# Gram blocks through DRAM: a compact image of the diagonal blocks, written by eight transfers and read by one

## The chip, the cores and the metric

The program runs on one core of a Trainium2 chip. The metric is device time in microseconds (us) for one execution. Before the change the median of three runs is 1347.51 us (1347.42 to 1351.27).

## What is computed

Three layers run one after another in one program: a linear attention with a delta rule, a mixture of eight experts with two experts per token, and a dense feed-forward layer. Only the first is touched:

```python
k_n = k / (np.linalg.norm(k, axis=-1, keepdims=True) + 1e-06)
for t in range(S):                      # B, H, S, D = 4, 8, 768, 48
    kt, vt, bt = (k_n[:, :, t], v[:, :, t], beta[:, :, t, None])
    y[:, :, t] = np.einsum('bhd,bhde->bhe', q[:, :, t], state)
    v_old = np.einsum('bhde,bhd->bhe', state, kt)
    state = state + bt[:, :, :, None] * np.einsum('bhd,bhe->bhde', kt, vt - v_old)
```

## The kernel before

**Tiling.** The 768 time steps are cut into 12 chunks of C = 64. The 32 pairs of batch and head lie as two halves of 64 partitions with U = 16 units each, so a chunk's Gram matrices `k k^T` (64 x 64 per pair) form one tile `KK[x % 3]` of 128 partitions x 16 units x 64 columns. Within a chunk the recurrence is a triangular solve. It is done by blocks: the four 16 x 16 diagonal blocks of each Gram matrix (NBK = 4, BK = 16) are inverted by substitution, one small triangular problem per partition (`solve`, L283), and the inverses are merged to 64 x 64 by matrix multiplications (`merge_gram` L734, `merge_left` L744, `couple` L753).

**The way through DRAM.** The Gram tile has the time step of a chunk on its partitions. The solver wants one block per partition, `Ain` of 128 partitions x 16 x 16: partition 32 blk + 16 half + u. That transposition goes through DRAM. `gram_out` (L308) stores the whole of `KK` in `img_k`, by one transfer per half of 64 rows x 4 KB. `gram_blocks_in` (L313) picks the diagonal blocks out of it, by four transfers (one per block row), each 32 partitions x 16 runs of 16 numbers, that is 512 runs of 64 bytes. After the solve, `inverse_out` (L320) stores the result `F` (128 x 4 KB), and `inverse_half_in` (L273) reads it back in eight transfers, each of 512 runs of 64 or 128 bytes, into the tile `inv` that the merges use.

**Order.** The order is written out by hand, and semaphores hold it together. In the loop over `c` (L335), SyncE (SP) handles chunk x = c + 3 and chunk y = c + 2: wait for `kk_ready` (ScalarE's copy of the Gram matrices out of the accumulators, L480), `gram_out(x)`, wait for `kk_out` (both stores have landed, L343), `gram_blocks_in(x)`, wait for `solved` of y, `inverse_out(y)`, wait for `inv_out`, `inverse_blocks_in(y)`. SP issues in order, so every later step stands behind every earlier one. The solve of chunk 0 is VectorE's (L548), those of chunks 1 to 11 are GpSimd's (POOL, L412); each waits for `diag_in` of its chunk (L286). TensorE (PE) waits in `merge_gram(x)` for `inv_in` (L735). ScalarE issues the loads of k, v and q from chunk 2 or 3 on, and must find `KK[x % 3]` stored before it writes it again (`kk_out`, L477).

Of the kernel before, what the change touches and what calls it, by code (L numbers as in the profile page):

```python
# [22 lines left out]
F32 = mybir.dt.float32  # L23
# [7 lines left out]
P = 128  # L31
# [84 lines left out]
def attention(nc, dims_of, q, k, v, beta, gate, noise, img_k, img_i, xs, ys, xall, ident, rt, region_rows, raw, raw0_loaded, first_weights, scattered):  # L116
# [4 lines left out]
    C = 64  # L121
    NCH = S // C
    BP = B // 2
    U = BP * H
    HG = 2
    H4 = H // HG
    BK = 16
    NBK = C // BK
# [7 lines left out]
    with ExitStack() as ctx:  # L136
# [3 lines left out]
        def sem(name):  # L140
            return ctx.enter_context(nc.semaphore(name))
# [8 lines left out]
        KK = [sb(f"KK{i}", [P, U, C]) for i in range(3)]  # L150
# [22 lines left out]
        Ain = [sb(f"Ain{i}", [P, BK, BK]) for i in range(2)]  # L173
# [18 lines left out]
        diag_in = [sem(f"diag_in{i}") for i in range(2)]  # L192
# [4 lines left out]
        kk_out = sem("kk_out")  # L197
# [47 lines left out]
        def wait(eng, s, n):  # L245
            if n > 0:
                eng.wait_ge(s, n)
# [10 lines left out]
        def rows(half):  # L258
            return slice(C * half, C * half + C)
# [23 lines left out]
        def solve(eng, E_, x, step, at):  # L283

            A, f, fn = Ain[x % 2], F[x % 2][:, 0, :, 0:BK], F[x % 2][:, 1, :, 0:BK]
            eng.wait_ge(diag_in[x % 2], 16 * NBK * (x // 2 + 1))  # L286
            wait(eng, inv_out, 16 * (x - 1))
            E_.tensor_tensor(A[:, :, :], A[:, :, :], bneg[:, x, :].unsqueeze(2).to_broadcast([P, BK, BK]), ALU.mult).then_inc(step, 1)
            E_.tensor_tensor(f, id16[:, :, :], bs[:, x, :].unsqueeze(2).to_broadcast([P, BK, BK]), ALU.mult).then_inc(step, 1)
            pr_of = fprod[min(x, 1)]  # L290
            for j in range(BK - 1):
                kk, ii = j + 1, BK - 1 - j
                pr = pr_of[:, 0:kk * ii].rearrange("p (k i) -> p k i", i=ii)
                eng.wait_ge(step, at + 2 + 2 * j)
                E_.tensor_tensor(pr, A[:, j + 1:BK, j].unsqueeze(1).to_broadcast([P, kk, ii]),
                                 f[:, 0:kk, j].unsqueeze(2).to_broadcast([P, kk, ii]), ALU.mult).then_inc(step, 1)
                eng.wait_ge(step, at + 3 + 2 * j)
                E_.tensor_tensor(f[:, 0:kk, j + 1:BK], f[:, 0:kk, j + 1:BK], pr, ALU.add).then_inc(step, 1)
            eng.wait_ge(step, at + STEPS)
            if x > 0:  # L300
                wait(eng, solved, x)
            E_.tensor_copy(fn.rearrange("p t s -> p s t"), f).then_inc(solved, 1)
# [3 lines left out]
        @block.sync  # L306
        def _(sp):
            def gram_out(x):  # L308
                for half in range(2):
                    sp.dma_start(img_k[:, U * C * half:U * C * (half + 1)],  # L310
                                 KK[x % 3][rows(half), :, :].rearrange("p u t -> p (u t)")).then_inc(kk_out, 16)

            def gram_blocks_in(x):  # L313
                for blk in range(NBK):
                    pitch = img_k.shape[1]
                    sp.dma_start(Ain[x % 2][2 * U * blk:2 * U * blk + 2 * U, :, :],
                                 bass.AP(img_k.tensor, blk * (BK * pitch + BK), [[C, 2 * U], [pitch, BK], [1, BK]])
                                 ).then_inc(diag_in[x % 2], 16)

            def inverse_out(x):  # L320
                sp.dma_start(img_i, F[x % 2][:, :, :, :].rearrange("p m t s -> p (m t s)")).then_inc(inv_out, 16)

            def inverse_blocks_in(x):
                for half in range(1 if x == 0 else 2):
                    inverse_half_in(sp, x, half)

            load_k(sp, 0)
            load_k(sp, 1)
            load_k(sp, 2)
            sp.dma_start(bs[:, :, :], beta).then_inc(beta_in, 16)  # L330
            load_q(sp, 0)
            load_q(sp, 1)
            load_v(sp, 0)

            for c in range(FIRST, NCH):  # L335
                x, y = c + 3, c + 2
                if there(x):
                    sp.wait_ge(kk_ready, BP * (x + 1))
                    wait(sp, diag_in[(x - 1) % 2], 16 * NBK * ((x + 1) // 2))
                    gram_out(x)  # L340
                if there(x):
                    wait(sp, solved, x - 1)
                    sp.wait_ge(kk_out, 32 * (x + 1))  # L343
                    gram_blocks_in(x)
                if x == 0:
                    load_v(sp, 1)
                    load_q(sp, 2)
                    sp.dma_start(rt["wgn"][:, :, :], gate).then_inc(gate_in, 16)
                    sp.dma_start(rt["nz"][:, :, :], noise).then_inc(noise_in, 16)
                if there(y):  # L350
                    sp.wait_ge(solved, y + 1)
                    if y < 2:
                        sp.wait_ge(blocks_zeroed, 2 * y + 2)
                    wait(sp, inv_in[(y - 1) % 2], 32 * NBK * ((y + 1) // 2))
                    inverse_out(y)
                if there(y):
                    if c >= 0:
                        sp.wait_ge(x0_mm, BP * (c + 1))
                    sp.wait_ge(inv_out, 16 * (y + 1))
                    inverse_blocks_in(y)  # L360
                if c == 8:
                    for dst, src in first_weights:
                        sp.dma_start(dst, src).then_inc(raw0_loaded, 16)
                if c >= 9:
                    for n in range(TAILS):
                        at = TAIL[0] + P * (TAILS * (c - 9) + n)
                        if at < TAIL[1]:
                            sp.wait_ge(zero_made, 1)
                            sp.dma_start(ys[at:at + P, :], zero[:, :]).then_inc(tail_cleared, 16)
            sp.wait_ge(tail_cleared, 16 * ((TAIL[1] - TAIL[0]) // P))  # L370
# [59 lines left out]
        def _(act):  # L430
# [17 lines left out]
            for c in range(FIRST, NCH):  # L448
                if there(c + 3):
                    x = c + 3  # L450
# [23 lines left out]
                    copy_u(c, x1_mm, u_ready)  # L474
                if there(c + 3):
                    x = c + 3
                    wait(act, kk_out, 32 * (x - 2))  # L477
                    for bp in range(BP):
                        act.wait_ge(kk_mm, BP * x + bp + 1)
                        nc.scalar.copy(KK[x % 3][:, H * bp:H * bp + H, :].rearrange("p u t -> p (u t)"), banks[GB + bp][:, :]  # L480
                                       ).then_inc(kk_ready, 1)
                if there(c + 4) and c > -2:
                    roots(c + 4)
                if c >= 0:
                    for bp in range(BP):
                        t = BP * c + bp
# [1074 lines left out]
def program(nc, dims_of, q, k, v, beta, gate, noise, w1, w2, w_in, w_out, out):  # L1561
    B, H, S, D, E = dims_of
    N = B * S
    img_k = nc.dram_tensor("gram_image", (P // 2, 2048), F32, kind="Internal").ap()
    img_i = nc.dram_tensor("inverse_blocks", (P, 1024), F32, kind="Internal").ap()
    region_rows = N + 256
    rows = -(-(2 * N + (E + 1) * 256 - E) // P) * P
    xs = nc.dram_tensor("expert_in", (E * region_rows, H * D), F32, kind="Internal").ap()
    ys = nc.dram_tensor("expert_out", (rows, H * D), F32, kind="Internal").ap()
    with ExitStack() as ctx:  # L1570
# [4 lines left out]
        half = DM // P * F  # L1575
# [59 lines left out]
```

## Time and profile before

| what | value |
|---|---|
| median of three runs | 1347.51 us |
| the profiled execution | 1350.93 us |
| its span, first to last instruction | 1349.2 us |
| mean granted TensorE clock | 0.954 |
| PE busy in the span | 1249.7 us (93%) |
| DVE, ACT, POOL busy | 474.7, 364.4, 428.1 us |
| DMA queue of SP and its 16 engines | 105248 packets, 60.21 MB |
| transfers gram_image<-KK | 24 of 256 KB |
| transfers Ain<-gram_image | 48 of 32 KB |

The profile comes from one execution, so its rows add up to its own 1350.93 us and not to the median. Times of rows are counted from the start of the span. In a row, "idle before" is the time in which that engine had nothing running, and the name behind the arrow is what ended it. "SPq" rows are transfers being issued; the time shown is that of the issue, not of the transfer.

### The profile page before, as it was taken

How to read it: one execution, taken by the hardware profiler on the slowest of the kernel's cores; microseconds unless marked ns; L12 is line 12 of the kernel's file. 1: busy time of each engine (PE TensorE's matmuls, PEld its weight loads, DVE VectorE, ACT ScalarE, POOL GpSimd, SP SyncE). 2: the span in 40 equal slices, each digit the busy share in tenths (PEclk: the TensorE clock that was granted, in tenths of full speed). 3: DMA queues.
4: the chain of work that ended last, by engine and by line, in shares of the span. 5: the costliest groups of instructions: out<-in, count | busy, mean ns of one | idle time of the engine just before them, and what ended most of it. 6: DMA issues, size and time to landing. Idle time of an engine off the chain costs nothing. (4 is left out here: it accounts for less than half of the span.)

```text
span 1349.2 us, 33694 instructions
## 1 busy us (share of the span) xinstructions
PE 1249.7 (93%) x14474; PEld 1189.0 (88%) x14475; DVE 474.7 (35%) x1097; ACT 364.4 (27%) x735; POOL 428.1 (32%) x526
## 2 busy tenths in 40 slices
PE   4899899989579999999899999976999999999998
PEld 4889898889479999999899999974989898989897
DVE  5333233433632222222222222224343334343432
ACT  3122222321412222222222222232232323232322
POOL 3545334457453707070707433404101010110000
PEclk8998889899779999999999999996999999999999
DMA  5555346469443313223133131413111101010001
GB/s 168 104 132 113 89 106 150 87 199 310 171 153 128 131 45 107 80 61 126 42 132 126 49 140 47 140 35 94 36 35 34 37 25 45 23 47 0 24 0 24
DMA packets 124114, 121.26 MB, mean 90 GB/s; under 512 B 81312, under 2 KB 105232, under 8 KB 123632
## 3 DMA queue, kind: packets, MB, share of 16 engines
q1 hardware_dynamic: 105248, 60.21, 16.8%
q0 software_dynamic: 12624, 47.19, 10.2%
q10 hardware_dynamic: 6144, 12.39, 3.0%
q8 instruction: 81, 1.33, 0.4%
q14 instruction: 17, 0.14, 0.0%
HBM read 74.93 MB, written 44.83 MB: 89 GB/s over the span
## 5 line engine op out<-in xcount | busy, mean ns | idle before, releaser
L1248 DVE SCALAR_TENSOR_TENSOR hlo<-mbank,hhi 128x256 fp32r<-128x256 f32 x232 | 98.6, 425 | 351.3 <-ACT hhi L1201 351.3
L1201 ACT ACTIVATE hhi<-mbank 128x256 fp32r<-128x256 f32 x232 | 89.2, 384 | 365.8 <-PE mbank L1287 365.8
L1137 POOL TENSOR_TENSOR whi<-raw,unit 128x6144 fp32r<-128x6144 f32 x8 | 83.4, 10422 | 274.4 <-PE mbank L1300 262.6
L1300 PE MATMUL mbank<-whi,hhi 128*128 128x384 f32 x464 | 161.8, 349 | 0.0
L1300 PE MATMUL mbank<-wlo,hhi 128*128 128x384 f32 x464 | 157.4, 339 | 0.0
L1300 PE MATMUL mbank<-whi,hlo 128*128 128x384 f32 x464 | 156.4, 337 | 0.0
L1482 DVE SCALAR_TENSOR_TENSOR xall<-xall,mbank 128x512 f32<-128x512 f32 x96 | 66.1, 689 | 238.1 <-ACT xall L1418 238.1
L1380 POOL DMA_INDIRECT xall<-expert_out,slots x48 | 48.2, 1004 | 289.2 <-DVE xall L1441 228.2
L1418 ACT ACTIVATE xall<-mbank,three 128x512 f32<-128x512 f32 x96 | 66.1, 689 | 269.9 <-PE mbank L1517 269.9
L1531 PE MATMUL mbank<-whi,ghi 128*128 128x384 f32 x384 | 131.2, 342 | 0.2
L1531 PE MATMUL mbank<-wlo,ghi 128*128 128x384 f32 x384 | 129.9, 338 | 0.0
L1531 PE MATMUL mbank<-whi,glo 128*128 128x384 f32 x384 | 129.7, 338 | 0.0
L1287 PE MATMUL mbank<-xThi,whi 128*128 128x256 f32 x696 | 121.4, 283 | 6.7 <-issue 6.7
L1287 PE MATMUL mbank<-xTlo,whi 128*128 128x256 f32 x696 | 121.6, 284 | 0.0
L1287 PE MATMUL mbank<-xThi,wlo 128*128 128x256 f32 x696 | 121.4, 283 | 0.0
L1287 PEld LDWEIGHTS mbank<-xThi,whi 128*128 128x128 f32 x696 | 110.5, 189 | 7.3 <-issue 7.3
L1139 POOL TENSOR_TENSOR wlo<-raw,whi 128x6144 fp32r<-128x6144 f32 x8 | 107.6, 13455 | 0.7
L1287 PEld LDWEIGHTS mbank<-xTlo,whi 128*128 128x128 f32 x696 | 99.8, 190 | 0.0
L1287 PEld LDWEIGHTS mbank<-xThi,wlo 128*128 128x128 f32 x696 | 99.7, 190 | 0.0
L1300 PEld LDWEIGHTS mbank<-whi,hhi 128*128 128x128 f32 x464 | 87.3, 188 | 2.0
L1300 PEld LDWEIGHTS mbank<-wlo,hhi 128*128 128x128 f32 x464 | 87.3, 188 | 0.0
L1300 PEld LDWEIGHTS mbank<-whi,hlo 128*128 128x128 f32 x464 | 87.3, 188 | 0.0
(232 smaller groups left out, 2083.3 us busy)
## 6 DMA issues: line engine op xcount, KB each, us to landing
raw<-in_moe_w POOLq DMA_DIRECT2D x14, 1536.0 KB, 8.6
xin<-expert_in SPq DMA_DIRECT2D x30, 384.0 KB, 3.2
expert_out<-yb SPq DMA_DIRECT2D x29, 384.0 KB, 2.5
gram_image<-KK SPq DMA_DIRECT2D x24, 256.0 KB, 3.4
inverse_blocks<-F SPq DMA_DIRECT2D x12, 512.0 KB, 3.5
qT<-in_q ACTq DMA_DIRECT2D x9, 512.0 KB, 6.7
out<-xall SPq DMA_DIRECT2D x48, 96.0 KB, 2.1
vin<-in_v ACTq DMA_DIRECT2D x10, 384.0 KB, 4.6
```

The costliest lines, as they stand in the source:

```text
L1137: nc.gpsimd.tensor_tensor(whi[par][:, :], raw[:, :], unit[:, 0:1].to_broadcast([P, WC]), ALU.mult).then_inc(hi_split, 1)
L1139: nc.gpsimd.tensor_tensor(wlo[par][:, :], raw[:, :], whi[par][:, :].bitcast(F32), ALU.subtract).then_inc(w_ready, 1)
L1201: nc.scalar.activation(hhi[:, f, :], bank[b][:, 0:TE], ACT.Relu).then_inc(hhi_done[b], 1)
L1248: nc.vector.scalar_tensor_tensor(out=hlo[:, f, :], in0=bank[b][:, 0:TE], scalar=0.0, in1=hhi[:, f, :].bitcast(F32), op0=ALU.max, op1=ALU.s ...
L1287: last = nc.tensor.matmul(bank[b][:, 0:TE], w[par][:, j * F + f * P:j * F + f * P + P], x[:, j, :], start=(n == 0), stop=(n == 3 * JD - 1))
L1300: last = nc.tensor.matmul(bank[6 + r][:, 0:DM], h[:, f, r * P:(r + 1) * P], w[par][:, WH + f * DM:WH + (f + 1) * DM], start=(f == 0 and n ...
L1380: pool.indirect_dma_start(gy[:, r, x, :], None, ys, bass.IndirectOffsetOnAxis(ap=slots[x][:, t:t + 1], axis=0)).then_inc(gathered[r], 16)
L1418: nc.scalar.activation(tb[:, b, :], bank[b][:, :], ACT.Relu, bias=three[:, 0:1]).then_inc(relu_done[b], 1)
L1482: nc.vector.scalar_tensor_tensor(out=gf[:, b, :], in0=tb[:, b, :], scalar=6.0, in1=bank[b][:, :], op0=ALU.min, op1=ALU.mult).then_inc(g_dr ...
L1531: last = nc.tensor.matmul(bank[4 + r][:, 0:DM], g[:, f % GR, r * P:(r + 1) * P], w[1][:, f * DM:(f + 1) * DM], start=(f == 0 and k == 0), ...
```

## The change

Of each Gram tile only the 16 x 16 blocks on the diagonal are stored: eight transfers (block row x half), each 16 partitions x 16 units x 16 numbers, that is 256 runs of 64 bytes, written to an image that already has the solver's layout, 128 rows x 256 numbers. One transfer of 128 rows x 1 KB then loads `Ain`. The counts that the waits use follow: eight stores per chunk instead of two, one load instead of four.

```diff
             def gram_out(x):
-                for half in range(2):
-                    sp.dma_start(img_k[:, U * C * half:U * C * (half + 1)],
-                                 KK[x % 3][rows(half), :, :].rearrange("p u t -> p (u t)")).then_inc(kk_out, 16)
+                for blk in range(NBK):
+                    for half in range(2):
+                        at = C * half + BK * blk
+                        sp.dma_start(bass.AP(img_k.tensor, (2 * blk + half) * U * BK * BK, [[BK, BK], [BK * BK, U], [1, BK]]),
+                                     KK[x % 3][at:at + BK, :, BK * blk:BK * blk + BK]).then_inc(kk_out, 16)
 
             def gram_blocks_in(x):
-                for blk in range(NBK):
-                    pitch = img_k.shape[1]
-                    sp.dma_start(Ain[x % 2][2 * U * blk:2 * U * blk + 2 * U, :, :],
-                                 bass.AP(img_k.tensor, blk * (BK * pitch + BK), [[C, 2 * U], [pitch, BK], [1, BK]])
-                                 ).then_inc(diag_in[x % 2], 16)
+                sp.dma_start(Ain[x % 2][:, :, :], img_k.rearrange("p (t s) -> p t s", t=BK)).then_inc(diag_in[x % 2], 16)
...
-                    wait(sp, diag_in[(x - 1) % 2], 16 * NBK * ((x + 1) // 2))
+                    wait(sp, diag_in[(x - 1) % 2], 16 * ((x + 1) // 2))
                     gram_out(x)
...
-                    sp.wait_ge(kk_out, 32 * (x + 1))
+                    sp.wait_ge(kk_out, 32 * NBK * (x + 1))
                     gram_blocks_in(x)
...
-                    wait(act, kk_out, 32 * (x - 2))
+                    wait(act, kk_out, 32 * NBK * (x - 2))
...
-    img_k = nc.dram_tensor("gram_image", (P // 2, 2048), F32, kind="Internal").ap()
+    img_k = nc.dram_tensor("gram_blocks", (P, 256), F32, kind="Internal").ap()
```

The waits in `solve` change in the same way (`16 * (x // 2 + 1)`). Line numbers behind `gram_blocks_in` fall by two.

SP's program at its start, before: chunk 0 up to the first inverse. `KK0` and `Ain0` belong to chunk 0, `KK1` and `Ain1` to chunk 1.

```order
L310 DMA gram_image<-KK0 64x1024 x2
L316 DMA Ain0<-gram_image 32x16x16 x4
L268 DMA vin1<-in_v 128x768
L271 DMA qT2<-in_q 128x1024
L348 DMA rt_wgn<-in_gate 128x48
L349 DMA rt_nz<-in_noise 128x192
L310 DMA gram_image<-KK1 64x1024 x2
L316 DMA Ain1<-gram_image 32x16x16 x4
L321 DMA inverse_blocks<-F0 128x1024
```

The same place with the change.

```order
L312 DMA gram_blocks<-KK0 16x16x16 x8
L316 DMA Ain0<-gram_blocks 128x256
L268 DMA vin1<-in_v 128x768
L271 DMA qT2<-in_q 128x1024
L346 DMA rt_wgn<-in_gate 128x48
L347 DMA rt_nz<-in_noise 128x192
L312 DMA gram_blocks<-KK1 16x16x16 x8
L316 DMA Ain1<-gram_blocks 128x256
L319 DMA inverse_blocks<-F0 128x1024
```

Nothing else moves: the six issues per chunk (two stores and four loads) become nine (eight and one), and the loads of v, q, gate and noise and the first inverse stand behind them in the same order. The same replacement is made in each of the 12 chunks, and no other engine's instructions change.

## Rows read from the trace of the kernel before

**Rows 1.** Busy time by stretch: engines (instructions), TensorE clock, DMA share, GB/s.

```profile
0.00:340.00 340.00, 295.51 (x8429) 283.57 (x8430) 129.31 (x377) 84.17 (x161) 159.96 (x431) 0.91 0.56 146
```

**Rows 2.** Waits, 0 to 330 us: total, times, longest.

```profile
POOL Ain L288 <- DMA Ain<-gram_image: 131.6, 11, 16.6
```

**Rows 3.** Timeline of SP's issues: start, length of the issue.

```profile
14.56 1.15 SPq L310 DMA_DIRECT2D gram_image<-KK  x2
18.32 2.03 SPq L316 DMA_DIRECT2D Ain<-gram_image  x4
...
28.09 1.93 SPq L316 DMA_DIRECT2D Ain<-gram_image  x4
32.55 0.34 SPq L321 DMA_DIRECT2D inverse_blocks<-F  x1
...
196.81 1.10 SPq L310 DMA_DIRECT2D gram_image<-KK  x2
...
207.55 7.62 SPq L277 DMA_DIRECT2D inv<-inverse_blocks  x8
...
249.25 3.29 SPq L316 DMA_DIRECT2D Ain<-gram_image  x4
```

**Rows 4.** Timeline of DVE: chunk 0's first solve instruction, and the masking after it.

```profile
23.37 0.43 DVE L288 TENSOR_TENSOR Ain<-Ain,bneg 128x256 f32<-128x256 f32 x1 [7.53 <-DMA Ain<-gram_image]
...
32.37 1.26 DVE L541 TENSOR_TENSOR PT<-bank,maskT 128x512 f32<-128x512 f32 x2
```

**Rows 5.** Timeline of PE: a Gram product, merges, and gaps without a releaser.

```profile
33.78 3.32 PE L719 MATMUL bank<-kT 64*64 64x64 f32 x64 [12.12 <-DVE PT L541]
...
64.13 0.66 PE L741 MATMUL bank<-inv,KK 64*64 64x32 f32 x17 [1.20 <-issue]
...
198.63 2.02 PE L741 MATMUL bank<-inv,KK 64*64 64x32 f32 x64
...
223.20 1.97 PE L741 MATMUL bank<-inv,KK 64*64 64x32 f32 x62
...
276.42 0.94 PE L741 MATMUL bank<-inv,KK 64*64 64x32 f32 x25 [0.16 <-issue]
...
302.69 0.32 PE L697 MATMUL bank<-Un,PT 64*64 64x48 f32 x4 [2.73 <-issue]
```

**Rows 6.** SP's waits, 60 to 285 us (chunks 3 to 11).

```profile
SPq L343 <- DMA gram_image<-KK: 28.3, 9, 4.2
```

**Rows 7.** Line L316 from 18 to 21 us: landing.

```profile
DMA to landing us min/median/max: 2.8/3.1/3.5
```

**Rows 8.** The page: transfers by line, with us from issue to landing.

```profile
gram_image<-KK SPq DMA_DIRECT2D x24, 256.0 KB, 3.4
```

**Rows 9.** All issues of line L316, 12 chunks: ns, min, median, max.

```profile
L316 SPq DMA_DIRECT2D Ain<-gram_image x48: 308/489/1877, 18.3 to 279.3; - x48
...
DMA to landing us min/median/max: 1.7/2.3/4.5
```

**Rows 10.** The inverse loads: SP's timeline, and their landing from 178 to 187 us.

```profile
178.98 7.69 SPq L277 DMA_DIRECT2D inv<-inverse_blocks  x8
...
inv<-inverse_blocks SPq DMA_DIRECT2D x4, 32.0 KB, 4.3
```

**Rows 11.** Busy time by stretch: engines, TensorE clock, DMA share, GB/s.

```profile
100.00:104.00 4.00, 2.85 (x32) 2.65 (x32) 0.67 (x3) 1.90 (x3) 3.14 (x12) 0.83 1.14 235
104.00:108.00 4.00, 4.00 (x84) 4.00 (x82) 1.16 (x2) 0.48 (x1) 3.21 (x11) 0.50 0.51 58
...
300.00:304.00 4.00, 1.31 (x45) 1.31 (x45) 0.00 (x0) 0.48 (x1) 3.09 (x4) 1.00 1.03 392
```

**Rows 12.** Timeline of PE: line L664, 64 matmuls, at two clocks.

```profile
103.14 3.65 PE L664 MATMUL bank<-Vp,inv 64*64 64x48 f32 x64
...
288.69 2.07 PE L664 MATMUL bank<-Vp,inv 64*64 64x48 f32 x64
```

**Rows 13.** The page: SP's DMA queue over the span.

```profile
q1 hardware_dynamic: 105248, 60.21, 16.8%
```

More of the change, by code:

```diff
@@ L285, in solve @@
             A, f, fn = Ain[x % 2], F[x % 2][:, 0, :, 0:BK], F[x % 2][:, 1, :, 0:BK]
-            eng.wait_ge(diag_in[x % 2], 16 * NBK * (x // 2 + 1))
+            eng.wait_ge(diag_in[x % 2], 16 * (x // 2 + 1))
             wait(eng, inv_out, 16 * (x - 1))
```

## The prediction

> **What bounds the kernel now.** I read the stretches first [rows 1]. PE is busy for 295.51 of the first 340 us, which hold the attention, and that is the only part that the change touches; from 340 us on no line of it runs. So the question is whether PE's work in the first 340 us comes earlier or later. Then I read who waits for the solver's data [rows 2]. POOL waits 131.6 us for `Ain` in 11 waits, 12 us each. That looks like the thing to shorten, but POOL is not what PE waits for: its idle time is the slack of a solve that is handed over a period later, and no merge of PE appears as waiting for a DMA. The one wait of that kind with a consequence is DVE's, 7.5 us, at the start. The timelines of SP, DVE and PE [rows 3 to 5] show it as a chain: the stores of chunk 0 are issued at 14.56, its loads at 18.32, DVE starts the solve at 23.37 and has gone on to masking the scores at 32.37, and that releases PE's next Gram product at 33.78 after 12.12 us of idle time. A microsecond in this chain is a microsecond of the program.
>
> In the steady part SP has a chain too: stores, landing, loads, `inverse_out`, landing, eight inverse loads, and PE's `merge_gram` needs the last of these one period later. I take the tightest period. The inverse loads of chunk 7 are issued from 207.55 to 215.17 [rows 3]. From issue to landing such a load takes 4.3 us where it is recorded, one period earlier [rows 10]; counted from the start of the last issue, half a microsecond before the end, they are in at about 219.0. PE's merge of chunk 7 starts at 223.20 [rows 5]. The cover is 4.2 us. By the same reckoning chunk 6's loads, issued until 186.67 [rows 10], are in at 190.5 and its merge starts at 198.63 [rows 5]: 8.1 us. These two show the spread.
>
> **The change part by part.** The issue. Eight stores replace two. An issue of 512 short runs took 489 ns in the median of 48 (308 to 1877) [rows 9]; a new store has 256. The nearest row is this one, though it is a load, so 8 x 0.49 = 3.9 us stand against 1.15 us at the start and 1.10 later [rows 3]: +2.8. Below it could be 8 x 0.31 = 2.5; above, eight issues held back as the inverse loads are, 7.69 us [rows 10]; half as many runs at that pace are 3.85, the value taken again.
>
> The landing of the stores. Before, SP's next step came 18.32 - 15.71 = 2.6 us after the last issue at the start [rows 3], and SP waited 28.3 / 9 = 3.1 us in the steady part [rows 6]. The big stores take 3.4 us to land [rows 8], the small loads 1.7 to 4.5, median 2.3 [rows 9]. A quarter of the bytes is stored, and the first seven stores land while the next are issued. I take 2.5 us, ends 1.7 and 4.5: -0.1 at the start, -0.6 later.
>
> The load. Four issues took 2.03 us at the start, 2.6 in the mean of the nine groups from chunk 3 on, the longest of which, 3.29, is shown [rows 3]. One issue is 0.49: -1.5 and -2.1. Its landing: at the start the four landed in 2.8 to 3.5 us [rows 7], and DVE began 3.0 us after the last issue had ended. 128 runs of 1 KB carry the same 128 KB; no row shows such a load there, and the nearest are the 1.7 and 4.5 us of the same line [rows 9]. I take 2.5: -0.5.
>
> The sum. At the start 3.9 + 2.5 + 0.5 + 2.5 = 9.4 us against 23.37 - 14.56 = 8.8: +0.6 us on the path. In the steady part the stage before `inverse_out` is 3.9 + 2.5 + 0.5 = 6.9 against 1.1 + 3.1 + 2.6 = 6.8: no change, with 4.2 us of cover. Behind the issues at the start stand the loads of v, q, gate and noise and chunk 1's Gram stores; by the sum these come about 0.5 us later, and chunk 1's `Ain` about 1 us later. The first inverse is stored at 32.55, when DVE has solved; SP was done with the loads for chunk 1 at 28.09 + 1.93 = 30.02 [rows 3], so 2.5 us cover this. POOL's later solves start a little later and have 12 us each.
>
> The traffic. Per chunk 512 KB of stores become 128 KB: 12 x 384 KB is 4.7 MB of the queue's 60.21 [rows 13]. Short runs keep their number, 2048 per chunk, and change sides: stored, not loaded. What could this give PE? PE has gaps that end with "issue", nothing it waited for: 2.73 us at 302.69 [rows 5], where the DMA share is 1.03 [rows 11]. I read them as PE not being fed while the DMA engines are full. Eight gaps of this kind lie within 5 us of a Gram store or its block load, the first 1.20 us at 64.13 and the last 0.16 at 276.42 [rows 5], 4.4 us together, so 0 to -4.4; where the new stores crowd as the old ones, nothing. The full stretches of each period are those of the k, v, q and inverse loads (1.14 at 100 to 104 us [rows 11]), which stay. I take -0.3.
>
> The result is +0.6 - 0.3 = +0.3 us on 1350.93 us, the profiled execution. That one lies 3.4 us above the median of the runs shown, and the same +0.3 on the median gives 1347.8, say 1348.
>
> One rule speaks against the change. The inverse loads move 512 runs per issue, 32 for each of 16 DMA engines, at 7.69 / 8 = 0.96 us per issue: 30 ns per run, all of them reads of DRAM [rows 10]; no store of this kernel has runs under 1.5 KB. The Trainium skill (DMA: Bandwidth & Descriptors, Specifications) says that below 512 bytes a DMA engine reads, modifies and writes; no run shown here tests it for a store. By the row the short stores keep up with their issue; by the rule they would cost more than the reads they replace, which is the slower rival.
>
> **The rivals.** *Short stores are dearer than short reads.* Place: the eight stores, in every chunk. 2048 runs are 128 per engine; at the 30 ns of the crowded reads that is 3.8 us, the issue time, and free. At twice as much, 7.7 us, each stage is 3.8 us longer: all of it counts at the start, and the steady part just uses up the tightest cover of 4.2: 1348 + 3.8 = about 1352. That is the point from which it decides: at three times, 11.5 us, the stage grows by 7.6, more than the cover of 4.2 and less than that of 8.1; if half of the nine periods pay 3.4 us, it is 1348 + 7.6 + 15 = about 1371. For it speaks that a store to DRAM in short runs is nowhere in this trace and that runs of neighbouring time steps lie in one stretch of the image; against it, that each large store lands in 3.4 us for 256 KB and the new ones have 16 KB each.
>
> *Fewer gaps and a better clock.* The granted clock was 0.83 from 100 to 104 us, in which PE was busy for 2.85 of 4.00, and 0.50, the lower level of 1.2 GHz, in the next 4 [rows 11]. The 64 matmuls of L664 take 2.07 us at the full clock and 3.65 in this dip [rows 12]; 1.6 us for a third of a period's work of this kind makes a dip of 4 us cost 2 to 3. If the lighter traffic takes out 2 us of gaps and one dip, it is 1348 - 4.7 = 1343. For it: gaps lie beside full DMA stretches. Against it: the gaps before the dips lie in the stretch of the k, v, q and inverse loads, not in that of the Gram stores.
>
> *The same the other way.* SP's steps shift by a microsecond, an inverse load falls more squarely on the loads of k, v and q, one more dip and gap: +4.5, about 1352.5.
>
> *It does not shorten the load.* One transfer lands no earlier than four did, 3.5 us and not 2.5: +1 at the start, 1349, within the forecast's own range.
>
> **How the numbers follow.** The measurement can tell about 0.3% (4 us) from no change. Forecast, hidden or neutral: 0.60, 1344 to 1352 by its bounds. Cheaper gaps and a dip less: 0.18, about 1343. The same the other way: 0.09. Dearer stores: 0.13, half of it near 1352 and half at 1360 or beyond. Hence faster 0.18, same 0.60, slower 0.22. The range: down to 1342, which holds nearly all of the faster case; up to 1358, which leaves out the dear half of the slow one.
>
> **What would show it.** SP's eight issues take about 3.9 us, and DVE's first `Ain` instruction starts between 23 and 25 us; over 26 would mean dear stores. SP's wait between the last store and the load is 2 to 3 us. SP's queue moves about 55.5 MB. POOL's waits for `Ain` stay near 12 us each. No merge of PE waits for the inverse loads; if one does, the cover was mis-sized. The forecast is wrong if the stores land more than 4 us after the last issue, or if the attention's stretch ends more than 4 us earlier or later for a reason that these steps do not name.

## The result, and the profile after

The changed kernel takes 1342.26 us in the median of 20 runs, the kernel before 1350.59 us in 20 runs beside them: ratio 0.9929, interval 0.9900 to 0.9959. A second measurement (e5 below) gave 0.9899 (0.9852 to 0.9945). It is faster by 0.7 to 1.0%, where the forecast said no difference. Executions of one and the same kernel differ by about 20 us here (1343.29 to 1362.11 before, 1331.27 to 1352.19 after), so a difference between two profiles is not the effect: the profiled execution of the change took 1334.11 us and lies 8 us under its own median.

The span and SP's queue, from the page of the changed kernel; they answer to [rows 13].

```profile
span 1332.3 us, 33730 instructions
...
q1 hardware_dynamic: 105824, 55.49, 15.4%
```

SP's timeline of the changed kernel, start and length of issue: the start, and the period that answers to the one in [rows 3].

```profile
14.73 3.77 SPq L312 DMA_DIRECT2D gram_blocks<-KK  x8
21.23 0.34 SPq L316 DMA_DIRECT2D Ain<-gram_blocks  x1
...
180.13 4.83 SPq L312 DMA_DIRECT2D gram_blocks<-KK  x8
186.26 0.34 SPq L316 DMA_DIRECT2D Ain<-gram_blocks  x1
186.70 0.93 SPq L319 DMA_DIRECT2D inverse_blocks<-F  x1
190.02 8.48 SPq L277 DMA_DIRECT2D inv<-inverse_blocks  x8
```

DVE's first solve instruction and PE's first Gram product after it, as in [rows 4, 5].

```profile
23.48 0.42 DVE L288 TENSOR_TENSOR Ain<-Ain,bneg 128x256 f32<-128x256 f32 x1 [7.48 <-DMA Ain<-gram_blocks]
...
34.14 2.15 PE L717 MATMUL bank<-kT 64*64 64x64 f32 x42 [12.32 <-DVE PT L539]
```

From the waits of SP, 60 to 285 us, and of POOL, 0 to 330 us.

```profile
SPq L341 <- DMA gram_blocks<-KK: 15.4, 9, 2.9
...
POOL Ain L288 <- DMA Ain<-gram_blocks: 116.1, 11, 15.2
```

The stores' and the load's issues (ns) and landing (us), from the answers on their two lines.

```profile
L312 SPq DMA_DIRECT2D gram_blocks<-KK x96: 302/448/2275, 14.7 to 259.5; - x96
...
DMA to landing us min/median/max: 1.5/1.9/3.6
...
L316 SPq DMA_DIRECT2D Ain<-gram_blocks x12: 337/338/338, 21.2 to 262.5; - x12
...
DMA to landing us min/median/max: 2.0/2.7/3.9
```

What the forecast's sum spoke of came nearly as it said. From the first store to DVE's first solve instruction it is 8.75 us (8.81 before). SP's stage from the Gram stores to the inverse's store is 7.4 us in the mean of nine (7.0 before). Eight stores take longer to issue than the two did, the wait for them is shorter, and the single load wins most of the rest back. No merge waits for an inverse load. The gain is not on this path. Nor is it behind the attention: from its end on, all 20 profiles of this document take 999 to 1003 us.

It lies in PE's gaps and in the granted clock. These are busy times by stretch, of the kernel before (columns as in [rows 11]): the attention up to its last scores, then the nine periods without start and tail.

```profile
0.00:349.00 349.00, 304.51 (x8698) 292.33 (x8701) 132.96 (x400) 88.52 (x168) 159.99 (x431) 0.91 0.55 143
60.00:240.00 180.00, 165.86 (x4893) 159.90 (x4890) 62.14 (x139) 44.73 (x89) 72.46 (x234) 0.90 0.52 116
```

The same of the changed kernel, whose last scores are done at 329.9.

```profile
0.00:329.90 329.90, 290.52 (x8700) 278.71 (x8701) 133.91 (x400) 88.21 (x168) 159.92 (x431) 0.96 0.52 137
60.00:240.00 180.00, 167.85 (x5411) 160.84 (x5408) 72.85 (x193) 51.03 (x100) 76.13 (x245) 0.99 0.47 108
```

In equal 180 us PE is busy for about as long, at a mean clock of 0.99 and not 0.90, and so gets through 5411 matmuls and not 4893. In both profiles every fall of the clock after the start comes within a gap of PE or at most 2.5 us behind one, though not every gap is followed by one. Here is a fall of the kernel before: PE's gap in the timeline, then the stretches around it.

```profile
157.91 0.99 PE L664 MATMUL bank<-Vp,inv 64*64 64x48 f32 x15 [1.32 <-issue]
...
152.00:156.00 4.00, 4.00 (x83) 3.92 (x80) 1.21 (x3) 1.82 (x3) 3.21 (x11) 1.00 0.98 247
156.00:160.00 4.00, 2.68 (x63) 2.61 (x58) 0.96 (x2) 0.48 (x1) 3.08 (x12) 0.66 0.39 47
160.00:164.00 4.00, 4.00 (x97) 3.91 (x97) 0.63 (x2) 0.48 (x1) 0.56 (x1) 0.50 0.01 4
```

The changed kernel has three such falls where the kernel before has eight. This is one of the three; here PE's gap ends with a result of DVE, so a gap with a named cause can bring the clock down too.

```profile
238.78 1.44 PE L757 MATMUL bank<-inv,KK 32*32 32x32 f32 x46 [1.60 <-DVE inv L626]
...
236.00:240.00 4.00, 2.40 (x65) 2.12 (x63) 3.84 (x38) 0.86 (x2) 1.61 (x4) 0.79 0.85 290
240.00:244.00 4.00, 4.00 (x92) 3.85 (x88) 1.72 (x13) 0.60 (x1) 3.14 (x12) 0.50 0.73 159
```

**Where the gaps stand.** The gaps that end with "issue" make up 20.4 of the 25.3 us of gaps in the kernel before and 14.2 of 19.1 in the changed one. The page lists a queue called `instruction`; up to 349 us it brings 68 packets of 16 KB, one for about 256 of PE's 17549 instructions in that time. So I numbered PE's instructions of each trace (matmuls, weight loads and its other ones) in order of time. Of the 513 gaps with "issue" in the 20 profiles, from 36 us to the attention's end, 479 stand at number 193 or 194 of a block of 256, where chance would put 4; of the 94 over a microsecond all but one do. The rest include one gap of 0.7 us that is in every profile. Of the 82 gaps with a named releaser 4 lie near that number. So PE's gaps without a releaser come once per 16 KB of its code, always at the same place in it, which is where late code would stop it. The one of 2.73 us in [rows 5] holds the arrival of such a packet: the gap runs from 299.96 to 302.69, and this is the row of 300.41 to 301.75.

```profile
q8 instruction: 1, 0.02, 6.2%
```

In the 3 us ahead of a code packet the DMA engines are busy with other packets for a share of 0.62 in the mean where a gap of over 0.3 us follows (364 packets), and of 0.43 where none does (940). Lateness and traffic go together; that the one makes the other is not shown packet by packet.

**How much of it is the clock.** Two profiles are two executions. The mean granted clock is on record for more: 0.961 over the six executions of e5 against 0.955 over 26 of the kernel before beside them, which is about 104 and 121 us at the lower clock in a whole execution. The first measurement of the change has 0.958 over 19 (113 us), and the kernel before 0.953 to 0.957 (116 to 128 us) over the executions beside the experiments. So by the means the change saves 3 to 17 us at the lower clock, and not the 34 of the two profiles.

### The profile page after: what moved, and what is told of

Its sections match the earlier page's. It is cut to its first block and busy times, and to the rows that moved or that the text cites. A ratio compares the mean times of both kernels' runs of the same rounds, so it can differ in the third digit from the quotient of the medians.

```text
span 1332.3 us, 33730 instructions
## 1 busy us (share of the span) xinstructions
PE 1236.8 (93%) x14474; PEld 1176.6 (88%) x14475; DVE 475.5 (36%) x1097; ACT 364.0 (27%) x735; POOL 428.1 (32%) x526
## 3 DMA queue, kind: packets, MB, share of 16 engines
q1 hardware_dynamic: 105824, 55.49, 15.4%
```

## The experiments

Each was timed in five rounds beside the kernel before, on one of five chips, so ratios are to be compared and not medians. The table has, from each one's profile, the end of the attention (its last scores), PE's gaps from 36 us on, the time at the lower clock of 1.2 GHz up to the end (the row of the whole stretch gives it too, rounded: (1 - 0.91) x 2 x 349 = 63 for the kernel before), and what is left of the end after the gaps and 0.4 of that time. The 0.4 was fitted; [rows 12] give nearly the same without a fit, as 64 matmuls that take 2.07 us at the full clock take 3.65 at the lower one, which is 0.43 lost in each microsecond. One profile per kernel stands in a row: the ratios are the effects, the rest shows where one execution's time lay.

| kernel | median us | ratio (interval) | end | gaps | at 1.2 GHz | rest |
|---|---|---|---|---|---|---|
| before | 1350.59 | 1 | 349.0 | 25.3 | 61.3 | 299.2 |
| the change | 1342.26 | 0.9929 (0.9900 to 0.9959) | 329.9 | 19.1 | 27.2 | 299.9 |
| e5 the change again | 1339.11 | 0.9899 (0.9852 to 0.9945) | 338.1 | 21.9 | 44.3 | 298.5 |
| e1 short both | 1351.08 | 1.0005 (0.9970 to 1.0041) | 343.6 | 23.5 | 51.1 | 299.7 |
| e18 short loads from 3 | 1352.78 | 1.0029 (1.0004 to 1.0054) | 343.7 | 21.8 | 58.0 | 298.7 |
| e2 one load | 1350.15 | 0.9995 (0.9965 to 1.0026) | 346.1 | 22.8 | 61.3 | 298.8 |
| e10 one load, late | 1348.66 | 0.9967 (0.9935 to 0.9999) | 350.4 | 24.4 | 71.6 | 297.4 |
| e3 large again | 1351.96 | 0.9991 (0.9955 to 1.0026) | 344.9 | 21.1 | 61.4 | 299.2 |
| e16 large in quiet | 1349.46 | 0.9975 (0.9941 to 1.0009) | | | | |
| e7 large twice | 1359.95 | 1.0045 (1.0013 to 1.0078) | 366.9 | 29.6 | 92.1 | 300.5 |
| e4 small q | 1341.45 | 0.9930 (0.9896 to 0.9963) | 341.5 | 25.2 | 40.8 | 300.0 |
| e8 trimmed q | 1346.38 | 0.9951 (0.9919 to 0.9983) | 343.2 | 23.5 | 44.3 | 302.0 |
| e6 hardly any | 1348.45 | 0.9950 (0.9913 to 0.9988) | 349.9 | 19.1 | 78.5 | 299.4 |
| e9 hardly any, late | 1349.48 | 0.9965 (0.9933 to 0.9997) | 348.4 | 21.5 | 71.6 | 298.3 |
| e11 before, late | 1354.13 | 1.0013 (0.9987 to 1.0038) | 350.3 | 23.7 | 68.2 | 299.3 |
| e12 change, late | 1344.33 | 0.9943 (0.9915 to 0.9971) | 345.9 | 22.0 | 58.0 | 300.7 |
| e13 weights early | 1335.51 | 0.9898 (0.9851 to 0.9945) | 333.2 | | | |
| e14 before, weights early | 1353.89 | 0.9993 (0.9961 to 1.0025) | 350.1 | | | |
| e15 hardly any, weights early | 1343.52 | 0.9920 (0.9885 to 0.9956) | 342.7 | | | |
| e17 weights after chunk 0 | 1342.83 | 0.9954 (0.9924 to 0.9985) | 329.1 | 21.5 | 27.3 | 296.7 |

In 16 profiles the rest is 296.7 to 302.0 while the end runs from 329.1 to 366.9. So the attention's end moves with gaps and clock, and hardly with anything else. This is bookkeeping: it says where the time lies and not what put it there. (e13 to e15 have a longer wait for the first solve inside the counted stretch and are left out of the sum; e16's profile is of an execution 9 us above its median and is left out too.)

**Which side: the stores or the load.** Theory A: the large stores keep PE from being fed. Rival B: the short reads do. e1 takes the short stores with the old loads.

```diff
-sp.dma_start(img_k[:, U * C * half:U * C * (half + 1)], KK[x % 3][rows(half), :, :]...)
+sp.dma_start(bass.AP(img_k.tensor, blk * (BK * pitch + BK) + U * C * half, [[pitch, BK], [C, U], [1, BK]]),
+             KK[x % 3][at:at + BK, :, BK * blk:BK * blk + BK])        # 8 of them; the four block loads stay
```

> The changed kernel's eight short stores (256 runs of 64 bytes each) put only the diagonal blocks into the old image of 64 rows x 8 KB, and the four short loads of the kernel before read them: the stored bytes fall as in the change, the load side stays. Theory A (PE gains because the large stores of 4 KB rows no longer keep it from being fed, so it has fewer gaps without a releaser and spends less time at the half clock): as fast as the change or nearly, about 1342 to 1345, half-clock time in the attention near 18 us and not near 50. Rival B (the gain is on the load side: one load of long rows instead of 2048 short reads): about 1350 or above, since SP now issues eight stores and four loads.

Measured 1.0005. Its first solve starts 2.5 us later than the change's, as DVE's row shows, so it could not tell alone; e18 repeats it from chunk 3 on only, with the change's start.

```profile
25.94 0.43 DVE L288 TENSOR_TENSOR Ain<-Ain,bneg 128x256 f32<-128x256 f32 x1 [10.10 <-DMA Ain<-gram_image]
```

```diff
+to = bass.AP(img_k.tensor, ...compact...) if x < 3 else bass.AP(img_f.tensor, ...full image...)
+# x < 3: one load; x >= 3: the four block loads of the kernel before
```

> The changed kernel up to chunk 2; from chunk 3 on the eight short stores go to the old full image and the four short loads read it, as in the kernel with both sides short, without that one's late start. If only the large stores cost: ratio 0.990 to 0.994, since the bytes stored are those of the change. If the load side has a share (2048 short reads more per chunk and a stage 2.5 us longer): 0.995 to 1.000.

Measured 1.0029: with the short loads back the gain is gone, though the stored bytes are the change's. Its stage is also longer, 9.8 us in the mean and 2.4 more than the change's; e12 below, with 4.3 more, is still 0.57% faster than the kernel before, so lateness alone does not take the gain away. Its SP timeline, one period:

```profile
111.83 4.66 SPq L318 DMA_DIRECT2D gram_image<-KK  x8
117.83 2.93 SPq L326 DMA_DIRECT2D Ain<-gram_image  x4
120.86 0.43 SPq L331 DMA_DIRECT2D inverse_blocks<-F  x1
```

The other half, e2: the large stores stay and one long load replaces the short ones. It does not load the diagonal blocks.

```diff
-for blk in range(NBK): sp.dma_start(Ain[x % 2][2 * U * blk:2 * U * blk + 2 * U, :, :], ...)
+sp.dma_start(Ain[x % 2][:, :, :], bass.AP(img_k.tensor, 0, [[1024, P], [BK, BK], [1, BK]]))
```

> The kernel before with its two large stores, and one load of 128 rows x 1 KB of the image in place of the four short ones. What it loads is not the diagonal blocks, so the solve computes on other numbers; its instructions and the bytes moved are the same. Theory A (the large stores cost): about 1350, or a little less, as SP's stage is 2 us shorter. Rival B (the short reads cost): about 1342 or below, with half-clock time near 18 us.

Measured 0.9995, with a first solve at 21.29 us, 2.1 us earlier than before; that alone should have given 0.9985. So neither half was seen to bring the gain: A and B as stated both fall, and what is left is that it needs both.

**Adding the large stores back.** e3 is the change plus the old stores into an image that nobody reads; e16 makes them in the quiet part of the period; e7 is the kernel before with them twice.

```diff
+for half in range(2 if x >= 3 else 0):      # e3: behind the eight stores; e16: behind the inverse loads; e7: behind the two
+    sp.dma_start(img_d[:, U * C * half:U * C * (half + 1)], KK[x % 3][rows(half), :, :]...).then_inc(dd_out, 16)
```

> The changed kernel, which in chunks 3 to 11 also makes the old two large stores of the whole Gram tile into an image that nobody reads; the solver's load does not wait for them. Theory A (the large stores' traffic costs): back to about 1350, half-clock time near 50 us. Rival B (load side) and rival C (only the moments at which SP issues matter): near 1342, as SP's stage ahead of the load grows by only 1.1 us.

> The changed kernel, which in chunks 3 to 11 makes the old two large stores into an image that nobody reads, behind the inverse loads of the period and not among the Gram stores. Theory A (amount): the gain is lost as with the stores in their old place, ratio 0.998 to 1.001. Rival E (only full stretches at certain places of PE's program matter): between 0.990 and 0.994.

> The kernel before, in which from chunk 3 on the whole Gram tile is stored a second time into an image that nobody reads (512 KB more per chunk, two issues of SP). Theory A: slower than before, by something like what the change took away, 3 to 9 us: 1354 to 1360. Rival C' (what counts is where transfers fall against PE's code fetches and not how much there is): within 3 us of before, either way.

e3: 0.9991, the gain is lost. e16: 0.9975, two thirds of it or more are lost by the middle value, though its interval, 0.9941 to 1.0009, overlaps the change's. Its stores follow right behind the inverse loads. There the engines are busy for a share of 0.22 in the change, and of 0.72 in e16 (the last but one number):

```profile
198.60:202.60 4.00, 3.76 (x135) 3.50 (x136) 0.87 (x3) 0.48 (x1) 2.31 (x8) 1.00 0.22 31
...
108.00:112.00 4.00, 4.00 (x126) 3.94 (x122) 0.56 (x1) 0.48 (x1) 2.19 (x8) 0.66 0.72 161
```

e7: 1.0045, slower than before. These three came as theory A had them, e16 just outside its range. How full the engines are in one Gram stage shows in a row each. The change:

```profile
83.80:90.70 6.90, 6.52 (x232) 6.26 (x230) 4.08 (x11) 1.06 (x3) 0.00 (x0) 1.00 0.20 24
```

The kernel before:

```profile
87.30:95.80 8.50, 7.83 (x271) 7.65 (x268) 5.17 (x13) 1.08 (x4) 0.00 (x0) 1.00 0.35 75
```

e18, short both ways:

```profile
111.83:120.86 9.03, 8.59 (x282) 8.20 (x280) 5.65 (x13) 1.46 (x5) 0.00 (x0) 1.00 0.23 26
```

e7, large twice:

```profile
90.55:98.43 7.88, 7.88 (x283) 7.84 (x280) 5.18 (x13) 1.05 (x3) 0.00 (x0) 1.00 0.58 147
```

The last but one number is the share of the 16 engines; times the length it is their time in the stage: 1.4 us for the change, 2.1 for e18, 3.0 before, 4.6 for e7 (means of eight or nine stages: 1.4, 2.3, 2.8, 4.5). The stored bytes fall by three quarters in e18, and engine time only by a fifth in the means (by 30% in the stages shown), since 4096 short runs cost time without carrying much. The change is the only one of the four that has neither large rows nor more than 2048 short runs. By this measure e18 should still have kept a third to a half of the gain, and it kept none.

**Other traffic.** e4 is the kernel before with small loads of q from chunk 3 on (its scores there use old q); e8 is the change with q's empty partitions left out and q's load behind the copy of G32.

```diff
-eng.dma_start(qT[x % 3][:, :, :], q[x])
+eng.dma_start(qT[x % 3][:, 0:n, :], q[x][:, 0:n, :])                      # e4: n = 1 of 8 from chunk 3 on
+eng.dma_start(qT[x % 3][C * bp:C * bp + D, :, :], q[x][C * bp:C * bp + D])  # e8: for bp in range(BP)
```

> The kernel before, in which the loads of q for chunks 3 to 11 bring one of eight heads (64 KB in place of 512 KB), so the scores of these chunks use older q. Nothing else changes. Theory A in its general form (any large transfer in the attention costs PE gaps and clock): faster than before by more than the change brought, as 448 KB per chunk go from the fullest stretch: 1340 or below. If only the Gram stores' own place matters: 1350, within 3 us.

> The changed kernel, in which the loads of q from chunk 3 on leave out the 16 + 16 partitions that hold only zeros (two loads of 48 partitions, 384 KB in place of 512 KB per chunk) and are issued behind ScalarE's copy of G32 and not ahead of it. Theory A: 2 to 3 us below the change, 1339 or 1340, by a quarter of what the small q loads gave. Rival C (only the Gram transfers' place counts): 1342.

e4: 0.9930. 448 KB per chunk less on ScalarE's queue give the old kernel the ratio that the change gives on SP's (0.9929), which fits two queues that meet at the same engines. (The Trainium skill says so in DMA: Bandwidth & Descriptors, Rules for kernel authors: transfers from different issuers run on the same 16 engines and interleave. This run is in line with it and does not show the interleaving itself.) e8: 0.9951, not the 2 to 3 us below the change that theory A gave it. Its rest of 302.0 is the largest of all, so the new order of issues may have cost about 2 us; one profile does not show it.

**Less than the change.** e6 keeps from chunk 3 on one of the eight stores and 16 of 128 rows of the load, so the solver works on old numbers; e5 is the change itself beside it.

```diff
+for blk in range(NBK if x < 3 else 1): for half in range(2 if x < 3 else 1): ...
+n = P if x < 3 else BK;  sp.dma_start(Ain[x % 2][0:n, :, :], ...[0:n, :, :])
```

> The changed kernel once more, on the chip of the next three, for a second ratio and a second profile of it. All theories: ratio near 0.993, about 8 to 10 us below before. If its first ratio was an accident of executions that differ by 20 us among themselves, 1.00. In the six profiles so far the end of the attention is 299.5 us plus PE's gaps from 36 us on plus 0.4 of its half-clock time, within 0.6 us; this profile should fit that sum as well.

> The changed kernel, in which from chunk 3 on only one of the eight stores is made and the load brings 16 of 128 rows, so the solver works on old numbers. Theory A (DMA work of any kind in the attention costs PE gaps, and gaps cost clock): below the change, about 1336 to 1340. Rival C (only the large stores cost): as the change, 1342.

e5 repeats the result (0.9899). e6 gives 0.9950: faster than before, but not faster than the change, which theory A had wanted. Its mean clock, 0.957 over ten executions, is hardly above the 0.955 of the kernel before beside it. Its stage is short (SP's inverse store comes 2.7 us after the Gram store in the mean), so the next four move the stage. They put seven transfers of 1 KB behind the load: e9 with hardly any Gram traffic (one unit of 16 stored, 64 bytes per row loaded), e10 on e2, e11 on the kernel before, e12 on the change.

```diff
+for n in range(7 if x >= 3 else 0):
+    sp.dma_start(img_t[7 * x + n].rearrange("(p s) -> p s", s=BK), bs[0:BK, 0, :]).then_inc(tiny_out, 16)
```

> The changed kernel, in which from chunk 3 on each of the eight stores brings one of 16 units and the load 64 of 1024 bytes per row (the solver works on partly old numbers), and SP then issues seven tiny transfers of 1 KB, so that the stage from the stores to the inverse's store is about as long as in the change (near 7 us). Theory A (amount of DMA work): clearly below the change, ratio 0.985 or less. Theory D (what matters is where SP's inverse transfers fall against ScalarE's loads of k, v, q, and little else): as the change, ratio 0.990 to 0.993. The kernel with hardly any Gram traffic had 0.995 with an early stage.

> The kernel before with its large stores and one long load (not the diagonal blocks), and seven tiny transfers behind the load from chunk 3 on, which make up for the 2.2 us by which its stage was shorter. Theory A: the load side's share of the gain appears, ratio 0.995 or 0.996, of which 0.0015 is the start that comes 2.1 us earlier. Theory D: stage as before, so ratio 0.9985 from the start alone, and the early stage had cost nothing.

> The kernel before with seven tiny transfers behind the four block loads of each chunk from 3 on: the inverse's store and loads come about 2.2 us later, and the amount of DMA work hardly changes. Theory A: 1.000 within the interval. Theory D: a difference of 5 us or more, either way.

> The changed kernel with the same seven tiny transfers behind the one load: the inverse's store and loads come about 2.2 us later. Theory A: as the change, ratio 0.990 to 0.993. Theory D: the change's gain is gone or halved, 0.995 or above, if its stage lay well and no longer does.

The seven took 4.2 us in place of the 2.2 that I had counted; e9's SP timeline:

```profile
91.23 0.34 SPq L319 DMA_DIRECT2D Ain<-gram_blocks  x1
91.61 4.22 SPq L347 DMA_DIRECT2D tiny_image<-bs  x7
95.94 1.05 SPq L322 DMA_DIRECT2D inverse_blocks<-F  x1
```

So e9's stage is 11 us and not the 7 that it was built for, and its 0.9965 does not isolate the amount. e11 (1.0013) and e12 (0.9943) say what over 4 us of lateness cost: nothing seen on the kernel before, and 0.1 or 0.4% on the change, by which of its two ratios one takes, within the intervals. Where SP's steps fall (rival D) is then not what makes the old kernel slow, and most of the change's gain outlives the lateness; that a part of it hangs on the place is not ruled out, as e12's interval, 0.9915 to 0.9971, holds D's 0.995. e10's 0.9967 (0.9935 to 0.9999), less 0.15% for its early start, leaves the load side of the old kernel a share of about 0.2%.

**The tail.** In e9 PE stops for 3.30 us near 290 us, where 3 MB of weights and the scatters fill the engines, and the clock stays low for long. PE's row, then two of seven such stretches:

```profile
293.58 0.32 PE L701 MATMUL bank<-Un,PT 64*64 64x48 f32 x4 [3.30 <-issue]
...
294.00:298.00 4.00, 4.00 (x96) 4.00 (x95) 0.69 (x1) 0.41 (x1) 3.08 (x4) 0.58 1.06 407
...
314.00:318.00 4.00, 4.00 (x51) 3.96 (x53) 0.32 (x2) 0.23 (x1) 3.08 (x4) 0.50 1.05 387
```

e13 (the change), e14 (before) and e15 (e9) load the weights early, on ScalarE's queue; e17 is e13 with a wait for chunk 0's blocks ahead of them.

```diff
-if c == 8: for dst, src in first_weights: sp.dma_start(dst, src)...
+if c == -2:                                   # ScalarE, behind its first load of k
+    act.wait_ge(diag_in[0], 16)               # e17 only
+    for dst, src in first_weights: act.dma_start(dst, src).then_inc(raw0_loaded, 16)
```

> The changed kernel, in which the first expert's weights (3 MB) are loaded by ScalarE's queue at about 24 us, where PE waits for the first solve anyway, and not by SP at about 272 us. Theory A with the tail (full DMA engines starve PE wherever they meet it; at 282 us and on it is the weights and scatters): the gap of 2.2 to 2.9 us near 290 us goes or shrinks and so does the half-clock time behind it, ratio 0.985 to 0.989. If that gap comes from the scatters alone: as the change, 0.990 to 0.993. If the early load delays the first chunks: slower than the change.

> The kernel before with the same early load of the weights. Theory A with the tail: ratio 0.993 to 0.997, and the distance to the changed kernel with early weights is again 8 to 12 us. If the change's gain was an interplay with the tail, the two are equal.

> The kernel with hardly any Gram traffic and SP's stage kept long by seven tiny transfers, with the early load of the weights. Theory A with the tail: now at or below the changed kernel with early weights, 0.983 to 0.989, since what spoiled it (20 to 27 us of half clock behind 282 us) is gone. If less Gram traffic than the change's gives nothing more, or the short stores themselves help: above the changed kernel with early weights, by 4 us or more.

> The changed kernel with the expert weights loaded early by ScalarE's queue, now only after chunk 0's blocks have landed (about 23.5 us). If the 3.8 us by which the first solve came later in the early-weights kernel were the weights' crowding of chunk 0's load, they come back: ratio 0.985 to 0.988, below 0.9898. Against it: chunk 1's stores and load now meet the weights, and if the inverse of chunk 1 comes too late for its merge, the ratio is 0.990 or above.

The tail is healed in e13: no gap of over a microsecond from 280 to 300 us, and the clock is whole. The start pays: PE's first Gram product after the solve comes 3.1 us later. The stretch, and that product:

```profile
280.00:300.00 20.00, 19.10 (x562) 18.25 (x558) 7.45 (x28) 3.98 (x8) 15.41 (x22) 1.00 0.73 221
...
37.26 3.00 PE L717 MATMUL bank<-kT 64*64 64x64 f32 x58 [15.45 <-DVE PT L539]
```

e13: 0.9898, as the change alone and not below 0.989, as theory A with the tail had wanted; a gain at the tail and a loss at the start. e14: 0.9993, with that product 9.8 us later than before, as its row shows:

```profile
43.57 3.17 PE L719 MATMUL bank<-kT 64*64 64x64 f32 x64 [21.77 <-DVE PT L541]
```

The distance from e14 to e13 is 0.95%, about 13 us, but 6.3 us of it lie at the start, between the two products just shown. What is left, about 0.5%, is the change's effect elsewhere, with no interval of its own. e15: 0.9920, not under e13, and with the same start. So the tail was not what hid a gain of e6 and e9: below the change's traffic no further gain was seen, tail or no tail. e17 did not improve on e13 (0.9954). Its first Gram product comes early again, at 33.23, but chunk 1's transfers now meet the weights, as its expectation feared: SP stores chunk 0's inverse at 37.34 us (36.03 in e13, 32.91 in the change), ScalarE's loads of that inverse and its next copy of the Gram matrices follow it, and PE waits for the copy. The first row is e17's, the second e13's:

```profile
43.43 3.32 PE L728 MATMUL bank<-qT,kT 64*64 64x64 f32 x64 [6.88 <-ACT KK L475]
...
42.01 3.32 PE L727 MATMUL bank<-qT,kT 64*64 64x64 f32 x64 [1.43 <-ACT KK L475]
```

So its start came no earlier in the end. Its own profile is all the same the fastest of all (span 1329.5 us): one profile is not a measurement. No version was shown to beat the change; e13's lower median, 1335.51 us of six runs, is not told apart from it.

## Why the prediction was wrong

*The start (+0.6)* measured -0.1 in the profile, 8.75 us against 8.81. The pieces: 3.77 us of issue (3.9), 2.7 to the load's issue (2.5), 0.34 for that (0.5), 1.9 until DVE starts (2.5).

*The stage (+0.1, called no change)* measured +0.4 us, and the cover held. Its pieces: 5.2 us of issue in the mean of nine (3.9), 1.8 of wait (2.5), 0.34 for the load (0.5). Stores land in 1.9 us in the median. The rival of dear short stores fell: the longest of the nine stages is 9.0 us, and a store is no dearer to the DMA engines than a read. While one chunk's eight stores ran, from 83.80 to 90.30 us, this row gives 16 x 6.5 us x 0.183 / 2176, about 9 ns for each packet; the short reads of the kernel before take 10 ns each in its trace.

```profile
q1 hardware_dynamic: 2176, 0.13, 18.3%
```

(The rule on transfers under 512 bytes that stood beside that rival, in DMA: Bandwidth & Descriptors, Specifications, of the Trainium skill, says that an engine reads and modifies before it writes; these rows show no cost of it beside the reads.)

*The queue* moved 55.49 MB, as predicted from 4.7 MB less.

*The traffic (-0.3, bounds 0 to -4.4)* is the step that failed. With the path unchanged, the whole 8 to 13 us by which the medians fell are this term's. Three things were wrong in it. First, I counted only gaps beside a Gram transfer and let only these shrink. The experiments show that the place is a poor guide: e16 loses most of the gain, by its middle value, with stores in another part of the period, and e4 finds as much in q's loads. Second, the count itself was short: counted on both sides, 18 gaps with "issue" lie within 5 us of the issue of a Gram store or block load of the kernel before, 10.9 us together, and not eight with 4.4. Third, I left the clock out of the term, though [rows 11, 12] show its price. Each microsecond at 1.2 GHz costs 0.4 by the fit, and the three profiles have 61 of them before and 27 and 44 with the change: 7 to 14 us of time, against 3 to 6 from the gaps themselves. By the mean clocks of all these executions the clock's part is smaller: 0.4 x 17 = 7 us in e5, and 1 to 6 in the first measurement. Then the gaps, or something not found, must give the rest. The rival "fewer gaps and a better clock" had this mechanism and a time of 1343 us, so the first median, 1342.26, lies just inside the stated range by the room made for that rival, and e5's 1339.11 below it. That rival had 2 us of gaps and one dip of 4 us, less than was found, and I gave it 0.18 because the gaps ahead of the falls lay in other stretches. That they lie elsewhere was no argument, since the same engines serve all stretches.

*What is shown and what is not.* Shown: the gain is in gaps and clock, not on SP's path; large stores added back in their old place lose it; the short loads put back lose it as well; 448 KB less of q give the same ratio; PE's gaps with no releaser stand at one fixed place in each 16 KB block of its code. Argued only: that the traffic is what makes a block late, for which the ratios and the shares of 0.62 and 0.43 speak. Open: why the effect is not in proportion. One half of the change alone measured 0.3% at most (e10, whose interval reaches 0.65%), both give 0.7 to 1.0%, and nearly no Gram traffic gives 0.35 to 0.8%. Neither bytes (e18), nor engine time (e18, e6), nor the moment of SP's steps (e11, e12), nor the tail (e15) orders all the kernels. The gaps hint at why: only about 60 such places lie between 36 us and the attention's end, and 18 to 32 of them had a gap in each profile, so traffic may count only where it meets one; no run moved these places to test it.

## What to carry to other kernels

Where TensorE runs on long unrolled code, count the DMA engines' time as a cost of TensorE even when nothing waits for the transfer: here 384 KB of stores per chunk less, and 2048 short reads made into as many short stores and one load, all well covered, were worth 0.7 to 1.0%. Look at which of TensorE's instructions the unexplained gaps stand before: a fixed step between them points to its code. Price a gap with the lower clock behind it, not with its own length. And where executions differ by 20 us, read mechanisms from profiles and effects from ratios: the profile of the change alone would have claimed 17 us.

## What the runs showed of the hardware

That PE's gaps without a releaser come 256 instructions apart, or a multiple of that: 479 of 513 stand at number 193 or 194 of a block. That a gap of PE can cost far more in clock than in idle time: in e9 3.30 us without work are followed by more than 24 us at 1.2 GHz, in which PE is busy nearly throughout. Seven 1 KB stores in a row cost SP 4.2 us to issue, 0.6 each, about as much as a 16 KB one in the same place (5.2 us for eight). A stored run of 64 bytes took a DMA engine about 9 ns, a loaded one 10. And an early load of 3 MB moved a chain of small transfers by 3.1 us in the changed kernel (e13) and 9.8 us in the old one (e14).
